# Scores first in the attention's visit of a fused attention and mixing kernel

## The diff under test

In the loop over visits TensorE now takes the stages of a visit in the order that a stable sort gives: the scores first, then all others in the order they had. In visits 6, 9, 12, 15 and 18 the order output (c), key-value (c), scores (c + 1) becomes scores (c + 1), output (c), key-value (c). The other engines keep their order: VectorE still takes the state update of chunk c before the masks of chunk c + 1. Batch 0's own attention has another loop and is not touched.

```diff
                     channels1(b, n)
                     if nxt is not None:
-                        for stage_ in SLOTS[n]:
+                        for stage_ in sorted(SLOTS[n], key=lambda stage_: stage_[0] != "scores"):
                             slot(nxt, *stage_)
                     if n:
                         channels2(b, n - 1)
```

## The program it belongs to

```python
# gated linear attention
f = 1 / (1 + exp(-f_logit))
for t in range(S):
    state = f[:, :, t, :, None] * state + einsum('bhd,bhe->bhde', k[:, :, t], v[:, :, t])
    y[:, :, t] = einsum('bhd,bhde->bhe', q[:, :, t], state)
x = y.transpose(0, 2, 1, 3).reshape(B, S, H * D)
# token and channel mixing: w_tok1 768x256, w_tok2 256x768, w_ch1 384x1536, w_ch2 1536x384
u = x + (relu(x^T @ w_tok1) @ w_tok2)^T
z = u + relu(u @ w_ch1) @ w_ch2
# gated convolution: w_in 384x1024, conv_w 3x1024, w_out 1024x384
h = relu(z @ w_in)
out = (h * sigmoid(conv3(h, conv_w))) @ w_out
```

## Baseline

| | |
|---|---|
| median of 3 runs | 657.61 us (656.09 to 657.96) |
| profiled execution, its own time | 656.09 us |
| its span | 654.0 us |
| TensorE matmul busy | 642.5 us (98%) |
| VectorE busy | 413.4 us (63%) |
| ScalarE busy | 234.1 us (36%) |
| GpSimd busy | 145.5 us (22%) |
| mean granted TensorE clock | 0.999 |

### Its profile

One profiled execution on the slowest core, in us unless ns is written; L12 is line 12 of the kernel. 1 busy time (PEld: TensorE's weight loads), 2 busy tenths in 40 slices (PEclk: granted clock), 3 DMA queues, 4 the chain that ended last, 5 costly groups with the idle time before them and its releaser, 6 DMA issues.

```text
span 654.0 us, 12897 instructions
## 1 busy us (share of the span) xinstructions
PE 642.5 (98%) x5044; PEld 626.7 (96%) x5044; DVE 413.4 (63%) x628; ACT 234.1 (36%) x493; POOL 145.5 (22%) x135
## 2 busy tenths in 40 slices
PE   7899999999999999999999999999999999999997
PEld 6789999999999999999999999999999999999997
DVE  7968868428667724775752721314976876876875
ACT  3664424214133322322332311212444433533443
POOL 6631422402222521123240253340020000000000
PEclk9999999999999999999999999999999999999999
DMA  6695754515455442354452382210025104100202
GB/s 178 182 239 156 181 126 111 146 37 146 112 130 124 113 113 80 104 146 116 113 145 53 107 321 81 73 49 0 1 73 180 39 1 161 57 1 2 73 0 74
DMA packets 117026, 67.75 MB, mean 104 GB/s; under 512 B 65280, under 2 KB 109824, under 8 KB 116960
## 3 DMA queue, kind: packets, MB, share of 16 engines
q1 hardware_dynamic: 116048, 63.73, 35.1%
q0 software_dynamic: 912, 3.16, 1.6%
HBM read 45.23 MB, written 21.63 MB: 102 GB/s over the span
## 4 chain that ended last, share of the span: by engine, by line
PE 93%; DVE 3%; SPq 1%; ACT 1%; issue 1%; DMA 1%; POOL 0%; DVEq 0%; ACTq 0%; POOLq 0%
PE bank L621 84%; PE bank L639 3%; PE bank L675 3%; PE bank L682 2%; PE bank L660 1%; SPq L340 1%; DVE attn L1175 1%; DVE p_sb L1157 1%; DMA f_raw<-in_f_t 1%; DVE conv_acc L1441 0%; PE bank L744 0%; DVE w_tok_l L1216 0%; ACT w_tok_h L938 0%; DVE inv_p L1164 0%; POOL k_raw L564 0%
## 5 line engine op out<-in xcount | busy, mean ns | idle before, releaser
L1320 DVE SCALAR_TENSOR_TENSOR h_l<-bank,h_h 128x384 fp32r<-128x384 f32 x96 | 52.7, 551 | 137.8 <-ACT h_h L1035 137.4
L1035 ACT ACTIVATE h_h<-bank 128x384 fp32r<-128x384 f32 x96 | 47.2, 492 | 200.9 <-PE bank L621 200.9
L621 PE MATMUL bank<-h_h,w_ch_h 128*128 128x384 f32 x288 | 98.9, 343 | 0.0
L621 PE MATMUL bank<-h_h,w_ch_l 128*128 128x384 f32 x288 | 96.4, 335 | 0.0
L621 PE MATMUL bank<-u_h,w_ch_l 128*128 128x384 f32 x288 | 96.3, 334 | 0.0
L621 PE MATMUL bank<-u_h,w_ch_h 128*128 128x384 f32 x288 | 96.2, 334 | 0.0
L621 PE MATMUL bank<-u_l,w_ch_h 128*128 128x384 f32 x288 | 96.2, 334 | 0.0
L621 PE MATMUL bank<-h_l,w_ch_h 128*128 128x384 f32 x288 | 65.5, 335 | 0.0
L560 POOL TENSOR_TENSOR q_sc<-q_raw,p_sb 128x512 f32<-128x512 f32 x24 | 31.0, 1290 | 154.5 <-DVE p_sb L1157 154.5
L1441 DVE SCALAR_TENSOR_TENSOR conv_acc<-h_sb,conv_sb,conv_acc 128x768 f32<-128x768 f32 x62 | 63.8, 1029 | 2.2
L621 PE MATMUL bank<-w_out_h,g_h 128*128 128x384 f32 x192 | 64.2, 335 | 0.1
(11 more groups left out here) (129 smaller groups left out, 1180.8 us busy)
## 6 DMA issues: line engine op xcount, KB each, us to landing
f_raw<-in_f_t SPq DMA_DIRECT2D x48, 96.0 KB, 2.9
q_raw<-in_q_t SPq DMA_DIRECT2D x48, 96.0 KB, 2.7
k_raw<-in_k_t SPq DMA_DIRECT2D x48, 96.0 KB, 2.8
v_nat<-in_v_rows SPq DMA_DIRECT2D x24, 192.0 KB, 2.9
stage<-in_moe_w_ch SPq DMA_DIRECT2D x6, 768.0 KB, 5.1
z_scratch_h<-stage SPq DMA_DIRECT2D x24, 192.0 KB, 2.0
z_scratch_l<-z_out SPq DMA_DIRECT2D x24, 192.0 KB, 2.1
z_h<-z_scratch_h SPq DMA_DIRECT2D x4, 1152.0 KB, 5.5
```

The lines of the kernel that those rows point to most:

```text
L621: mm = pe.matmul(dst, stationary(a), moving(c), start=start and n == 0, stop=stop and n == len(parts_) - 1, **kw)
L1035: act.activation(h2_hl[0][n % 2][:, :], mix[3 + n % 2][:, 0:HALF], ACT.Relu).then_inc(h2_hi, 1)
L1320: dve.scalar_tensor_tensor(h2_hl[1][n % 2][:, :], mix[3 + n % 2][:, 0:HALF], 0.0, h2_hl[0][n % 2][:, :].bitcast(F32), ALU.max, ALU.subtrac ...
```

## Timing with the edit

New time over old: 1.0053, so slower.

The changed kernel takes 660.09 us, median of 7 runs (659.84 to 662.19), against 656.21 us for the kernel before in the same comparison (7 runs, 655.86 to 658.54). The ratio is 1.0053, 95% interval 1.0037 to 1.0069: slower by 0.53%, or 3.9 us of the medians. The profiled executions took 660.09 and 656.09 us.

A forecast was written before the change was run, and what follows sets the result against it. TensorE was taken to set the time between 60 and 345 us. About 1.4 us in each of three batches (4.3 us) plus 0.3 us gave 657.6 + 4.6 = 662.2 us, range 660.0 to 664.5.

The forecast's parts named there:

- the starting value: Time of the kernel before, from which the forecast sum started: 657.6 us.
- TensorE sets the time there: Between 60 and 345 us the chain is TensorE matmuls end to end, without idle piece; later stages give nothing back.
- The wait for chunk 4's keys: Three batches: scaling ends at 217.46, scores would start at 216.44, so TensorE waits 1.02 us in each.
- A further 0.4 us in each batch: Visit before chunk 4's scores: VectorE about 1 us late, 0.50 us of room before its scan, keys perhaps 0.4 us later.
- 0.3 us for low halves and sums that come just in time: Other visits: VectorE's low halves and residual sums now come just in time, adding 0.3 us in all.
- the keys of most chunks come three or more microseconds early: For most chunks GpSimd has the scaled keys three or more microseconds early; chunk 4 is the exception.
- The way to the other side: Wide products straight to scores save about 0.2 us in 15 visits, key wait partly hidden: 656.0 us; faster 0.04.

## Looking back

### Why the prediction was right in its mechanism and too high in size

The forecast was 4.6 us more, 662.2 us; measured were 3.9 us more, 660.09 against 656.21 us. Of the 2.1 us by which the time was forecast too high, 1.4 lie in the starting value: the sum started from 657.6 us, the median of three runs, and the kernel before has 656.21 in seven. The other 0.7 us lie in the terms of the sum: in each of three batches a wait of 1.02 us and 0.4 us more of lateness on VectorE, and 0.3 us for work that comes just in time.

The main cause of the slower time is a new wait of TensorE for the scaled keys of chunk 4. The decays of that chunk start one visit later than the others', so its keys are ready about 1 us after the point at which the scores now stand, once in each of batches 1 to 3. Before the change the output and key-value products filled that time. The traces show 1.06 us of wait and 0.09 us behind it, three times, 3.4 us. With chunk 4's scores alone moved to the front the channel mixing was 3.5 us longer; with all but chunk 4's moved, 0.4 us; with the whole change, 3.9 us.

- **That TensorE sets the time there and nothing pays back the wait: right.** The prediction took it from a chain of matmuls without a gap between 60 and 345 us. The waits came out at the end in full: 3.5 us of wait and 0.4 us behind them, and the mixing and the medians were 3.9 us longer.
- **The wait for chunk 4's keys, read as 1.02 us: right.** The prediction set the end of the scaling (217.46 us) against the start that the scores would have (216.44). Measured 1.06 us, with 0.04 us from the end of the scaling to the first product, which the prediction left out.
- **A further 0.4 us in each batch, since VectorE would come about 1 us late to the scan for chunk 4: wrong, and this is the step that made the forecast too high.** 1.2 of the predicted 4.6 us rest on it; measured 0. With chunk 4's scores alone moved, VectorE was not late, and the wait was 1.06 us, the same as with the whole change. The prediction passed the whole delay of the key-value products, 1.09 us, down VectorE's queue and subtracted one idle time, the 0.50 us ahead of the scan. The idle times ahead of the masks (0.20 us) and of the residual sums (0.12 us), and operations that follow one another more closely, took up about 0.5 us before that. The same stretch of VectorE's timeline before and after (first fence before; the visits start at 203.68 and 205.46, so 1.78 us apart):

```profile
205.90 0.43 DVE L1184 TENSOR_TENSOR bank<-bank,state 128x96 f32<-128x96 f32 x2 [1.04 <-PE bank L660]
206.99 1.29 DVE L1175 TENSOR_TENSOR attn<-bank,causal 128x512 f32<-128x512 f32 x2 [0.20 <-PE bank L639]
208.40 1.49 DVE L1340 TENSOR_TENSOR z_out<-bank,u_h 128x384 f32<-128x384 f32 x3
209.80 1.49 DVE L1346 TENSOR_TENSOR z_out<-z_out,u_l 128x384 f32<-128x384 f32 x3
211.20 0.55 DVE L1320 SCALAR_TENSOR_TENSOR h_l<-bank,h_h 128x384 fp32r<-128x384 f32 x1
212.26 1.23 DVE L1157 TENSOR_TENSOR_SCAN p_sb<-decay,starts 128x512 f32<-128x512 f32 x1 [0.50 <-ACT decay L905]
```

```profile
208.77 0.43 DVE L1184 TENSOR_TENSOR bank<-bank,state 128x96 f32<-128x96 f32 x2 [2.13 <-PE bank L660]
209.57 1.28 DVE L1175 TENSOR_TENSOR attn<-bank,causal 128x512 f32<-128x512 f32 x2
210.77 1.48 DVE L1340 TENSOR_TENSOR z_out<-bank,u_h 128x384 f32<-128x384 f32 x3
213.56 0.55 DVE L1320 SCALAR_TENSOR_TENSOR h_l<-bank,h_h 128x384 fp32r<-128x384 f32 x1
214.04 1.23 DVE L1157 TENSOR_TENSOR_SCAN p_sb<-decay,starts 128x512 f32<-128x512 f32 x1
```

  Counted from the start of the visit the state update (L1184) comes 1.09 us later, the masks (L1175) 0.80, the residual sums (L1340) 0.59, the low half (L1320) 0.58, and the scan 0.00. The 0.50 us ahead of the scan, its wait for ScalarE's decays, took the rest. No idle time is left there, so the room was just enough.
- **0.3 us for low halves and sums that come just in time: right in kind, half the size.** The stretches of 54 wide products in the chain, 9.57 us before, take 9.59 in the visits with the scores of chunks 2 and 4, and 9.61 in one; that is 0.14 us in all. Not in the sum at all was that the scores take 0.07 us longer behind a wait, which is 0.3 us in four visits.
- **That the keys of most chunks come three or more microseconds early: too wide, and wrong for one.** Measured against the new place of the scores, in the kernel before they end 2.5 to 3.1 us early in 11 of the 12 visits that are not chunk 4's. In the twelfth, chunk 1 of batch 1, they made TensorE wait 0.33 us. There VectorE still splits weights, and GpSimd's scaling took 2.77 us instead of 1.29. The kernel before has the same row, and a scaling that ends at 71.52 us where the scores would have started at 71.25:

```profile
68.75 2.77 POOL L564 TENSOR_TENSOR k_raw<-k_raw,inv_p 128x512 f32<-128x512 f32 x1 [1.57 <-DVE inv_p L1164]
71.25 1.07 PE bank L675 x32
```

  With this chunk's scores put back too, the mixing was as long as before, 393.8 us. The prediction had the rows of chunk 4 in three batches and not this one. That these 0.4 us were missing from the sum was luck: they offset a third of the 1.2 us that it had too much.
- **The way to the other side, 0.2 us saved in each visit by a better sequence of tile shapes: did not happen.** No row or run shows such a saving. In the kernel with 11 of the 15 visits in the new order and no wait left, the mixing was the same to 0.1 us. The order cost and saved nothing here where the operands were there.

The terms as measured, 3.4 to 3.5 for chunk 4, 0.4 for chunk 1 of batch 1 and less than 0.1 for the rest, make the 3.9 us.

### What to carry to other kernels

Before a stage is moved ahead on the busiest engine, look up when its operands are ready in every pass, and above all in the pass whose producer has another place in the schedule: one irregular chunk in five made nearly all of the loss here. A delay handed to another engine is to be followed through each idle time on its way, since each one absorbs a part; subtracting only the last one overstates what arrives. Where the trace shows no gap on TensorE ahead of the stages that are swapped, as here, the new order has no wait to remove and can bring one; 11 visits reordered with their keys ready changed the mixing by less than 0.1 us.

### What the runs showed of the hardware

In these traces fp32 operations of VectorE and GpSimd with two inputs in SBUF slow each other when they run at the same time. With the residual adds moved beside the key scaling, three adds took 3.36 us instead of 1.49 (the longest one 1.64 us, where the kernel before and the changed one had 0.55 at most), and the scaling 1.44 instead of 1.27. In batch 1 the scaling of chunk 1's keys took 2.77 us beside the weight split of VectorE (1.74 us):

```profile
68.79 1.74 DVE L1216 TENSOR_TENSOR w_ch_l<-stage,w_ch_h 128x1536 fp32r<-128x1536 f32 x1
68.92 2.77 POOL L564 TENSOR_TENSOR k_raw<-k_raw,inv_p 128x512 f32<-128x512 f32 x1 [1.58 <-DVE inv_p L1164]
```

The same stands inside the path that makes TensorE wait, in every chunk. VectorE's second scan (inv_p) starts 0.08 us behind GpSimd's scaling of the queries and takes 2.29 us or more in all 18 chunks of batches 1 to 3. In batch 0, where its second operand is in a bank (PSUM), it starts 0.08 us behind the same scaling and takes 1.22 us. The first pair of lines is from the changed kernel, chunk 4 of batch 2, the second from batch 0 of the kernel before:

```profile
215.43 1.29 POOL L560 TENSOR_TENSOR q_sc<-q_raw,p_sb 128x512 f32<-128x512 f32 x1 [10.43 <-DVE p_sb L1157]
215.51 2.29 DVE L1164 TENSOR_TENSOR_SCAN inv_p<-decay,ends 128x512 f32<-128x512 f32 x1
```

```profile
6.86 1.28 POOL L560 TENSOR_TENSOR q_sc<-q_raw,p_sb 128x512 f32<-128x512 f32 x1 [1.65 <-DVE p_sb L1157]
6.94 1.22 DVE L1164 TENSOR_TENSOR_SCAN inv_p<-decay,bank 128x512 f32<-128x512 f32 x1
```

The scan is 1.07 us longer, as much as TensorE's wait for the keys of chunk 4 (1.06 us). Whether that wait would go if the scan did not run beside the scaling of the queries was not tested.

The Trainium skill, "SBUF — State Buffer", section "Who interferes with whom", says that a VectorE instruction with two SBUF inputs contends with a GpSimd instruction that reads SBUF, that the ports they share are an exclusive lock, and that the order of issue decides which of the two is held up. The traces agree in the main. The scaling of chunk 1's keys was issued 0.13 us behind the split, which had 1.61 us left, and is 1.48 us longer than the 1.29 us that it takes elsewhere. The scan behind the scaling of the queries, which had 1.21 us left, is 1.07 us longer, and the longest add beside GpSimd is 1.09 us longer.
